# A three-pass fp32r expert layer by one level of Strassen's scheme (Winograd form), up and down projections in two phases per token block

**Trace summary.** One profiled execution on the slowest core, in us unless ns is written; L12 is line 12 of the kernel. 1 busy time (PEld: TensorE's weight loads), 2 busy tenths in 40 slices (PEclk: granted clock), 3 DMA queues, 4 the chain that ended last, 5 costly groups with the idle time before them and its releaser, 6 DMA issues.

```text
span 857.2 us, 14605 instructions
## 1 busy us (share of the span) xinstructions
PE 822.5 (96%) x5269; PEld 739.1 (86%) x5269; DVE 331.4 (39%) x602; ACT 333.1 (39%) x624; POOL 281.8 (33%) x239
## 2 busy tenths in 40 slices
PE   6998999999999999999999999979799999999995
PEld 6887899999999999999999999838688888888884
DVE  3577234332232222222222222354455455455452
ACT  3465334333242222323223222623445545545443
POOL 3479244644223222332322322055311221221121
PEclk9999999999999999999999999979999999999998
DMA  9982211221221121322122140326464454464552
GB/s 315 306 301 99 74 49 62 74 71 39 74 74 43 67 73 65 119 75 74 37 74 73 47 145 1 127 48 104 135 196 154 158 188 159 157 183 158 170 174 97
DMA packets 43160, 99.45 MB, mean 116 GB/s; under 512 B 6913, under 2 KB 8067, under 8 KB 43110
## 3 DMA queue, kind: packets, MB, share of 16 engines
q1 hardware_dynamic: 37750, 87.39, 31.2%
q0 software_dynamic: 4944, 10.96, 4.3%
q10 hardware_dynamic: 432, 0.63, 0.2%
HBM read 89.50 MB, written 10.40 MB: 117 GB/s over the span
## 4 chain that ended last, share of the span: by engine, by line
PE 86%; POOL 4%; DMA 3%; issue 3%; ACT 1%; DVE 0%; POOLq 0%; SPq 0%; ACTq 0%; DVEq 0%
PE banks L1135 16%; PE banks L1136 16%; PE banks L1137 16%; PE banks L1167 6%; PE banks L1165 6%; PE banks L1166 6%; PE banks L1309 5%; PE banks L1310 5%; PE banks L1311 5%; POOL slot_table L490 1%; PE banks L1282 1%; PE banks L1100 1%; PE banks L1062 1%; PE banks L1086 1%; DMA slot_table<-rec,slot_i 1%
## 5 line engine op out<-in xcount | busy, mean ns | idle before, releaser
L428 POOL TENSOR_TENSOR wL<-wraw,wH 128x1024 fp32r<-128x1024 f32 x72 | 137.4, 1909 | 294.3 <-ACT wH L890 176.4
L1135 PE MATMUL banks<-xnH,wH 128*128 128x384 f32 x576 | 194.4, 337 | 1.4 <-DVE hid L644 1.4
L1137 PE MATMUL banks<-xnH,wL 128*128 128x384 f32 x576 | 194.3, 337 | 0.0
L1136 PE MATMUL banks<-xnL,wH 128*128 128x384 f32 x576 | 194.0, 337 | 0.0
L642 DVE TENSOR_TENSOR hv<-sig,banks 128x384 f32<-128x384 f32 x72 | 39.9, 554 | 281.6 <-PE banks L1137 281.6
L879 ACT ACTIVATE hidH<-hid 128x384 fp32r<-128x384 f32 x72 | 37.8, 525 | 205.7 <-DVE hid L644 205.7
L1135 PEld LDWEIGHTS banks<-xnH,wH 128*128 128x128 f32 x576 | 108.1, 188 | 4.9 <-issue 1.7
L1136 PEld LDWEIGHTS banks<-xnL,wH 128*128 128x128 f32 x576 | 108.1, 188 | 3.2
L1137 PEld LDWEIGHTS banks<-xnH,wL 128*128 128x128 f32 x576 | 108.0, 188 | 0.0
L1167 PE MATMUL banks<-wH,hidL 128*128 128x512 f32 x216 | 85.6, 396 | 0.0
L1165 PE MATMUL banks<-wH,hidH 128*128 128x512 f32 x216 | 85.0, 394 | 0.5 <-DVE hidL L646 0.5
(11 more groups left out here) (154 smaller groups left out, 1197.8 us busy)
## 6 DMA issues: line engine op xcount, KB each, us to landing
wraw<-w_moe SPq DMA_DIRECT2D x132, 256.0 KB, 3.2
wraw<-w_moe SPq DMA_DIRECT2D x36, 768.0 KB, 4.3
vr<-v_rows SPq DMA_DIRECT2D x15, 320.0 KB, 4.9
qt<-q_t SPq DMA_DIRECT2D x16, 288.0 KB, 5.3
y_rows<-y_sb SPq DMA_DIRECT2D x6, 768.0 KB, 6.9
kt<-k_t SPq DMA_DIRECT2D x15, 288.0 KB, 4.3
kr<-k_rows SPq DMA_DIRECT2D x16, 256.0 KB, 3.2
mask<-c_mask SPq DMA_DIRECT2D x4, 160.0 KB, 5.6
```

The lines of the kernel that those rows point to most:

```text
L428: nc.gpsimd.tensor_tensor(wL[:, p, c0:c1], wraw[:, p, c0:c1], wH[:, p, c0:c1].bitcast(F32), ALU.subtract).then_inc(s_l, 1)
L1135: mm(out_ap, wh, xh, start=first, stop=False)
L1136: mm(out_ap, wh, xl, start=False, stop=False)
L1137: return mm(out_ap, wl, xh, start=False, stop=last)
```

**Starting point.**

- time, median of 3 runs: 860.14 us (858.93 to 860.72)
- time of the profiled execution: 858.85 us
- its span in the trace: 857.2 us
- mean granted TensorE clock: 0.988 of full speed
- TensorE busy with matmuls: 822.5 us (96%)
- VectorE busy: 331.4 us (39%)
- ScalarE busy: 333.1 us (39%)
- GpSimd busy: 281.8 us (33%)
- chain that ended last, TensorE's share: 86%

**Task.**

```python
x = attention(q, k, v)                       # (2304, 512), fp32
# first expert layer
xn = x / sqrt(mean(x * x, -1) + 1e-6) * rms_g
g = xn @ w_gate                              # 512 -> 1536
val = xn @ w_val                             # 512 -> 1536
x = (g * sigmoid(g) * val) @ w_out           # 1536 -> 512
# second: routed experts
e = argmax(x @ moe2_w_gate)
out = prob[e] * sigmoid(x @ w_output_gate)[e] * (relu(x @ w1[e]) @ w2[e])
```

**Change tried.** The up projection of a slice is seen as a 2 x 2 block product: gate and value weights (rows) by the two halves of the 512 inputs (columns), times the inputs by the two halves of the block's 768 tokens. It is computed with seven products of blocks instead of eight, each of 6 matmuls of 384 columns (2 of k, 3 passes): 42 instead of 48. Three sums of input blocks are made once per block (T1, T2, T3, and the negated T4), in place in the input tile but for T3. Four sums of weight blocks (S1 to S4) are made for every slice of every block on VectorE, from the fp32 weights; then seven weight blocks and seven input blocks are split into high and low parts. The products add up partly in PSUM and partly through VectorE adds of copies that ScalarE makes (p_y, p_z, p_m5). Since this takes four PSUM banks, a block goes in two phases: first the up projection of all 12 slices, with the hidden values kept in SBUF in fp32, then the down projection of all 12, in six banks. The weights for the down projection are loaded and split apart from those for the up projection.

```diff
...
+        A11, A12, A22, S1, S2, S3, S4 = range(7)
+        B21, B11, B22, T1, T2, T3, NT4 = range(7)
+        X, Y, Z = (6, 1), 0, 7
+        DOWN = ((0, 6, 2), (3, 4, 5))
+        def x_part(blk, b):
+            lo, hi = slice(0, HALF), slice(HALF, BLOCK)
+            rows, cols = {B11: ((0, 2), lo), B21: ((2, 4), lo), NT4: ((2, 4), lo), T1: ((0, 2), hi),
+                          B22: ((2, 4), hi), T2: ((2, 4), hi)}[b]
+            return xs[:, blk, rows[0]:rows[1], cols]
...
+            def weights1_up(n):
+                if n < N1:
+                    sp.wait_ge(s_Lb, n - 1)
+                    sp.dma_start(wraw[:, n % 2, 0:UPC], plane(w_moe1, n % F1)[:, 0:UPC]).then_inc(s_wu[n % 2], 16)
...
+            def low_b(blk, b):
+                pool.wait_ge(s_BH, blk * 7 + (b + 1))
+                src = t3[:] if b == T3 else x_part(blk, b)
+                nc.gpsimd.tensor_tensor(BL[:, b], src, BH[:, b].bitcast(F32), ALU.subtract).then_inc(s_BL, 1)
+            def low_a(n):
+                if n < N1:
+                    pool.wait_ge(s_Ha, n + 1)
+                    src = wraw[:, n % 2, 0:2 * HK].rearrange("p (o n) -> p o n", o=2)
+                    nc.gpsimd.tensor_tensor(AL[:, n % 2, A11:A12 + 1, :], src, AH[:, n % 2, A11:A12 + 1, :].bitcast(F32),
+                                            ALU.subtract).then_inc(s_La, 1)
+            def low_S(n):
+                if n < N1:
+                    pool.wait_ge(s_HS, n + 1)
+                    nc.gpsimd.tensor_tensor(AL[:, n % 2, S1:S4 + 1, :], s_ab[:], AH[:, n % 2, S1:S4 + 1, :].bitcast(F32),
+                                            ALU.subtract).then_inc(s_LS, 1)
...
+            for blk in range(BLOCKS):
+                n0 = blk * F1
+                for f in range(F1):
+                    low_a(n0 + f + 2)
+                    low_S(n0 + f + 2)
+                    low_b22(n0 + f + 2)
+                    if f >= F1 - 2:
+                        low_down(n0 + f - F1 + 2)
+                for f in range(F1):
+                    if f < F1 - 2:
+                        low_down(n0 + f + 2)
+                    if blk + 1 < BLOCKS and f < 7:
+                        low_b(blk + 1, f)
...
+            def sums_b(blk, b):
+                lo, hi = slice(0, HALF), slice(HALF, BLOCK)
+                b11, b12 = xs[:, blk, 0:2, lo], xs[:, blk, 0:2, hi]
+                b21, b22 = xs[:, blk, 2:4, lo], xs[:, blk, 2:4, hi]
+                if b == T3:
+                    dve.wait_ge(s_xnf, NORMED[blk])
+                    wait(dve, s_BL, (blk - 1) * 7 + T3 + 1)
+                    i = V.tensor_tensor(t3[:], b22, b12, ALU.subtract)
+                elif b == T1:
+                    dve.wait_ge(s_T, 4 * blk + 1)
+                    i = V.tensor_tensor(b12, b12, b11, ALU.subtract)
+                elif b == T2:
+                    dve.wait_ge(s_T, 4 * blk + 2)
+                    dve.wait_ge(s_BL, blk * 7 + B22 + 1)
+                    i = V.tensor_tensor(b22, b22, b12, ALU.subtract)
+                else:
+                    dve.wait_ge(s_T, 4 * blk + 3)
+                    dve.wait_ge(s_BL, blk * 7 + B21 + 1)
+                    i = V.tensor_tensor(b21, b21, b22, ALU.subtract)
+                i.then_inc(s_T, 1)
+            def sums_three(n):
+                if n < N1:
+                    r = wraw[:, n % 2, :]
+                    dve.wait_ge(s_wu[n % 2], 16 * (n // 2 + 1))
+                    wait(dve, s_LS, n)
+                    V.tensor_tensor(s_ab[:, 0, :], r[:, 2 * HK:3 * HK], r[:, 3 * HK:4 * HK], ALU.add).then_inc(s_Sd, 1)
+                    V.tensor_tensor(s_ab[:, 2, :], r[:, 0:HK], r[:, 2 * HK:3 * HK], ALU.subtract).then_inc(s_Sd, 1)
+                    dve.wait_ge(s_Sd, 4 * n + 1)
+                    V.tensor_tensor(s_ab[:, 1, :], s_ab[:, 0, :], r[:, 0:HK], ALU.subtract).then_inc(s_Sd, 1)
+            def sums_last(n):
+                if n < N1:
+                    dve.wait_ge(s_Sd, 4 * n + 3)
+                    V.tensor_tensor(s_ab[:, 3, :], wraw[:, n % 2, HK:2 * HK], s_ab[:, 1, :], ALU.subtract).then_inc(s_Sd, 1)
...
+                if u == 9:
+                    sums_three(0)
+                    sums_last(0)
+                if u == 13:
+                    sums_three(1)
+                    sums_last(1)
+                    sums_b(0, T3)
+                    sums_b(0, T1)
                 if u == 14:
                     root(2, HALVE, TIMES)
+                    normalise(2, 0)
                 if u == 15:
+                    sums_b(0, T2)
+                    sums_b(0, NT4)
                     root(2, FIX)
...
+            def hidden(n, more=()):
+                x, f = banks[:, X[n % 2]:X[n % 2] + 1, 0:HALF], n % F1
+                dve.wait_ge(s_m1, n + 1)
+                dve.wait_ge(s_yc, n + 1)
+                wait(dve, s_hv0, n)
+                V.tensor_tensor(g0[:], x, p_y[:], ALU.add).then_inc(s_g0, 1)
+                sums_three(n + 2)
+                dve.wait_ge(s_m6, n + 1)
+                dve.wait_ge(s_zc, n + 1)
+                wait(dve, s_hv1, n)
+                V.tensor_tensor(g1[:], x, p_z[:], ALU.add).then_inc(s_g1, 1)
+                sums_last(n + 2)
+                dve.wait_ge(s_sig0, n + 1)
+                wait(dve, s_h0, n)
+                V.tensor_tensor(hv[:, 0:1, :], g0[:], sig[:, 0:1, :], ALU.mult).then_inc(s_hv0, 1)
+                dve.wait_ge(s_sig1, n + 1)
+                wait(dve, s_h1, n)
+                V.tensor_tensor(hv[:, 1:2, :], g1[:], sig[:, 1:2, :], ALU.mult).then_inc(s_hv1, 1)
+                dve.wait_ge(s_m7, n + 1)
+                dve.wait_ge(s_m5c, n + 1)
+                V.tensor_tensor(v1[:], x, p_m5[:], ALU.add).then_inc(s_v1, 1)
+                dve.wait_ge(s_v1, n + 1)
+                dve.wait_ge(s_hv1, n + 1)
+                V.tensor_tensor(hid[:, f:f + 1, HALF:BLOCK], hv[:, 1:2, :], v1[:], ALU.mult).then_inc(s_h1, 1)
+                for task in more[0:1]:
+                    task()
+                dve.wait_ge(s_m4, n + 1)
+                dve.wait_ge(s_hv0, n + 1)
+                V.tensor_tensor(hid[:, f:f + 1, 0:HALF], hv[:, 0:1, :], x, ALU.mult).then_inc(s_h0, 1)
+                for task in more[1:]:
+                    task()
+            def low_hidden(m):
+                n, a = m // 2, m % 2
+                dve.wait_ge(s_hidH, m + 1)
+                V.tensor_tensor(hidL[:, a, :], hid[:, n % F1, a * HALF:(a + 1) * HALF], hidH[:, a, :].bitcast(F32),
                                 ALU.subtract).then_inc(s_hidL, 1)
-            for i in range(2 * F1):
-                hidden(i, i % 2)
-                if 2 <= i < 6:
-                    normalise(2, i - 2)
-                elif 6 <= i < 10:
-                    normalise(3, i - 6)
-                elif 10 <= i < 13:
-                    root(3, i - 10)
-                elif 13 <= i < 17:
-                    normalise(4, i - 13)
-            with dve.Fori(F1, BLOCKS * F1) as i:
-                hidden(i * 2, 0)
-                hidden(i * 2 + 1, 1)
...
+            def copy_m5(n):
+                act.wait_ge(s_m5, n + 1)
+                wait(act, s_v1, n)
+                S.activation(p_m5[:], banks[:, Z:Z + 1, 0:HALF], ACT.Copy).then_inc(s_m5c, 1)
+            def copy_z(n):
+                act.wait_ge(s_m3, n + 1)
+                wait(act, s_g1, n)
+                S.activation(p_z[:], banks[:, Z:Z + 1, 0:HALF], ACT.Copy).then_inc(s_zc, 1)
+            def gate(n, a):
+                act.wait_ge(s_g1 if a else s_g0, n + 1)
+                wait(act, s_hv1 if a else s_hv0, n)
+                S.activation(sig[:, a:a + 1, :], (g1 if a else g0)[:], ACT.Sigmoid).then_inc(s_sig1 if a else s_sig0, 1)
...
+            def up_step(n):
+                copy_z(n)
+                gate(n, 0)
+                if n == 0:
+                    high_b(0, NT4)
+                high_a(n + 2)
+                gate(n, 1)
+                if n % F1 < F1 - 1:
+                    copy_y(n + 1)
+                high_S(n + 2)
+                if n % F1 < F1 - 1:
+                    copy_m5(n + 1)
+                high_b22(n + 2)
+                if n == 1:
+                    mean_square(BATCH - 1)
+                if n % F1 >= F1 - 2:
+                    high_down(n - F1 + 2)
+            def down_step(n, blk):
+                f = n % F1
+                if f < F1 - 1:
+                    high_hidden(2 * (n + 1))
+                    high_hidden(2 * (n + 1) + 1)
+                if f < F1 - 2:
+                    high_down(n + 2)
+                if blk + 1 < BLOCKS and f < 7:
+                    high_b(blk + 1, f)
...
-            def up1(blk, n, k, p, a):
-                c0 = blk * BLOCK + a * HALF
-                m = n * 2 + (2 * k + a)
-                pe.wait_ge(s_wLu, n + (k + 1))
-                for gv, s_read, s_done in ((0, s_hid, s_gate), (1, s_hv, s_val)):
-                    wait(pe, s_read, m)
-                    if isinstance(m, int) and m == 0:
```

(203 more changed lines are left out.)

258 lines of the change are left out of this document (141 added, 117 removed).

**Outcome.** New time over old: 1.0317, so slower.

The changed kernel takes 887.02 us (median of 9 runs, 882.67 to 892.16) against 860.39 us before: a ratio of 1.0317, 95% interval 1.029 to 1.0344. It is slower, by about 27 us, and the time lies 29 us above the top of the range that was given.

A forecast was written before the change was run, and what follows sets the result against it. TensorE alone was taken to set the pace in the first expert layer. From 860.1 us, less 37.6 for matmuls, plus 10 for late adds, 7 for phase changes and 5 at the attention's end: 844.5 us, range 831 to 858.

The forecast's parts named there:

- 216 matmuls fewer, 37.6 us off TensorE's path: First expert layer: six matmuls of 384 columns, an estimated 0.174 us each, leave each of 36 slices, saving 37.6 us.
- 10 us for adds that come too late: Up slices: VectorE's sums sometimes delay the second add queued behind them, costing 0.3 us a slice, 10 us in all.
- VectorE's 5.6 us and GpSimd's 4.4 us: Predicted work per up slice: VectorE's seven operations and four sums, 5.6 us; GpSimd's, about 4.4 us; the slice, 7.3 us.
- A slice waits over 1 us because two-operand work of the two engines slows one another: 870 us: Up slices: VectorE and GpSimd SBUF work delays three adds, 36 us, giving 870 us; slower overall had chance 0.08.
- 7 us at the three changes from up to down phase: Each phase change waits some 2.5 us for ScalarE's queue, a rounded copy and VectorE; 7 us for three blocks.
- 5 us at the end of the attention: VectorE and GpSimd are full there; about 5 us of sums and splits come on top, partly on the path: 5 us.

**Why the prediction was wrong.**

The prediction was 844.5 us (831 to 858), faster with 0.89; the kernel takes 887.0 us and is slower.

**The main cause.** VectorE's instructions with two inputs in SBUF and GpSimd's subtractions, which read SBUF too, do not run at the same time: one waits to the end of the other. A product of VectorE that takes 0.56 us undisturbed took 2.66 us when it started 0.14 us after a subtraction of 2.39 us. The change put seven of these on VectorE (four sums and three products) in every slice, where before the low part of the hidden values was the only one (two a slice), and left GpSimd with seven blocks of 256 columns to subtract. The two-input instructions of VectorE took 94 to 98 us more in the layer than undisturbed ones, and TensorE waited for the adds and the low parts queued behind them. With GpSimd's subtractions for the up weights cut to 8 columns, and nothing taken from VectorE, the kernel took 854.3 us, a ratio of 0.9928 (0.9899 to 0.9957) to the kernel before; with those for the down weights and for the second and third block's inputs cut as well, 843.1 us. With zeros written to the full width in place of the up weights' subtractions, so that GpSimd still ran there but read nothing, it took 852.3 us. So the holding that was taken away, with what hangs on it, costs about 44 us of the 887: the kernel without it is 1.9% faster than the one before, the real one 3.2% slower. (The cut subtractions also end sooner, but that is not where the time comes from: TensorE waited only 1.6 us of the layer for GpSimd, and VectorE 0.2 us.)

The Trainium skill states this, in "SBUF — State Buffer", section "Who interferes with whom": a VectorE instruction with two SBUF inputs contends with a GpSimd instruction that reads SBUF and not with one that only writes it, the shared port pair is an exclusive lock, and the order of issue decides who blocks. The traces agree: 2.66 us for 0.56 behind a subtraction of 2.39 us, 0.54 us with a PSUM operand, 0.41 and 0.55 us over a zero write, and, the other way round, 1.02 us in place of 0.73 for a subtraction of 256 columns beside a sum of VectorE that was not held.

**Point by point.**

- *216 matmuls fewer, 37.6 us off TensorE's path.* Right. With the holding away a slice takes 7.28 us (42 matmuls at 0.1735 us), and 7.3 was predicted; the matmuls need 37.5 us less.
- *10 us for adds that come too late.* This is the step that failed. The waits for the three adds cost TensorE 34.4 us from start to start (27.4 us by the table of waits, which counts only time in which TensorE stands idle). With the subtractions for the up weights cut, the same table has 8.2 us, all near the start of the first up phase and at the end of each: without the holding, 10 us was about right. I set VectorE's 5.6 us and GpSimd's 4.4 us each against the 7.3 us of a slice and found both to fit. But VectorE's two-input part (four sums of 0.41 and three products of 0.55, 3.3 us) and GpSimd's 4.4 us share one resource, and their sum, 7.7 us, does not fit into 7.3: the period of a slice was 7.96 us. In nine slices of the first block two tasks of normalising come on top, and over eight slices it was 8.64 us. The sum is only a guide, not a law: with the four sums cut to 8 columns it was under 7 us and the period still 7.68. I take it that instructions also meet by their place in time; no run shows that by itself.
- *A slice waits over 1 us because two-operand work of the two engines slows one another: 870 us.* I had named this as the strongest way to a slower kernel, and gave slower 0.08. The mechanism was the right one, and its 36 us for the adds were close; what puts the time at 887 is that the low parts of the hidden values were held as well, and the slow clock below. The trace before did hint at it: four products of 192 columns of the normalising, at 69.25 us, took 3.84 us while GpSimd was busy (one of them 1.55 us, another 0.47), against 0.61 us for one of 384 columns later. I read full engines there, not held ones.
- *7 us at the three changes from up to down phase.* Right: 7.5 us (3.5, 2.6 and 1.4). Not predicted were 8.4 us inside the first two down phases, which I took to be covered: there GpSimd subtracts the next block's inputs and the down weights, and holds the low parts of the hidden values. With those subtractions cut too they are gone: TensorE waits 3 times for these low parts and no longer 11 times.
- *5 us at the end of the attention.* The layer starts 3.6 us later; and then waits 1.6 us more for a low part from GpSimd, 1.8 us by the count from start to start.
- *Not in the sum: the clock.* TensorE's granted clock fell to half (1.2 in place of 2.4 GHz) in three stretches of the layer, 20.5 us together, after waits of 1.6, 2.1 and 2.1 us; the longest is 203 to 213 us, around the first change of phase. In them 33 steps from one matmul to the next take 0.32 us for 384 columns and 0.427 for 512, 5.8 us more than at full clock. The kernel before has no such stretch in this layer. The Trainium skill's "TensorE: Matmul & The Clock Gate", Part 1, says that the clock is gated by how busy the array has been; the trace agrees, with 0.51 granted after the waits there. Little of it hangs on the holding that the runs took away: with the up low parts cut 5.2 us are left, with all the cuts 5.5.

```profile
203.00:213.00 10.00, 6.22 (x16) 0.51 0.23 79
```

(The changed kernel's window around the first change of phase: length, TensorE busy, then the granted clock.)

By TensorE's starts: the layer's matmuls need 448.0 us before and 410.5 us after. Before, 7.7 us were lost on top. After it is 67.9 us: 34.4 for the adds, 15.8 for the low parts of the hidden values, 5.8 of slow clock, 5.5 for the longer first step after each of 54 waits (0.28 in place of 0.1735 us, at full clock), 2.9 for the norm's matmuls that now stand in the layer, 1.8 for GpSimd, and 1.7 of small gaps. 60.2 more lost, less 37.5 saved, are the 22.7 us by which the layer is longer.

**What is left open.** I can't say whether the slow clock costs more than its own steps, since no run kept TensorE busy through the changes of phase. The first up phase takes 105.6 us and the second 91.6 us even with all the cuts, where 504 matmuls need 87.4. Of the first, one wait of 4.6 us is the holding again: GpSimd still subtracted the first block's inputs there, and a sum of VectorE took 1.95 us in place of 0.41 beside it. The rest was not taken apart. The kernels with low parts cut use stale ones, so that 843.1 us measures the holding and is no kernel to be had.

**What to carry to other kernels.**

Before moving elementwise work to VectorE, sort its instructions by where their inputs lie: those with two SBUF inputs and GpSimd's SBUF-reading instructions behave as one queue, and their times have to be added up against the period, not each engine's alone. A sum that does not fit is a sure warning (7.7 us against 7.3 gave 7.96); one that fits is no promise (under 7 us still gave 7.68). A price read from a row is good only if the row's neighbours are: the 0.56 us of a two-input product came from a place where GpSimd stood still. Cutting the long instruction shortens one hold and not their sum; an input in PSUM is not held (0.54 us whatever GpSimd did), and taking the other engine's reading away took 33 us off this kernel.

**What the runs showed that I had not expected.**

- Cutting GpSimd's instructions to 256 columns brought the longest hold of a product from 2.1 us to about 0.5 us and left the slice at 7.95 us. The two engines then alternate, and pay in both directions: two pieces of 0.73 us took 2.04 us.
- A held instruction of VectorE ends a fixed time behind the end of GpSimd's, whatever it had waited: 0.28 or 0.29 us with 256 columns, 0.41 or 0.42 us with 384, in each of 79 such cases of the changed kernel's layer. That is 0.13 to 0.14 us less than its undisturbed duration.
- The three adds of a slice, with 1.04 us of TensorE to cover each add of 0.55 us, do keep up: in the steady slices TensorE's period was exactly that of its matmuls, 7.28 us, once GpSimd's subtractions were cut. There the short cover that I counted against the change was no cost; what is left of these waits (8.2 us) stands near the start of the first up phase and at the end of each.
